# Attention stage: the row sums travel through DRAM instead of TensorE, and x is scaled in a pass of its own, one pair later

## What was changed

The reciprocals of the row sums are stored to a DRAM tensor `den` and read back, broadcast over 64 partitions per head, into one of two `den_rows` buffers; SyncE issues the store, waits until it has landed, and issues the two loads. `spread_den` and its matmuls are gone from TensorE. VectorE copies `mixes` to xT unscaled (`x_out_raw`, at stage 2 of the next pair) and scales it in SBUF at stage 1 of the pair after that (`x_scale`); TensorE's next mix into `mixes` waits for the copy alone. VectorE takes the turned copies of groups 1, 3 and 5 (before: 3 and 5), ScalarE 0, 2 and 4; the two turn banks now simply alternate. The ring slots P1, P2 and P6 are loaded before SyncE waits for the last scores.

```diff
-        BY_DVE = (3, 5)
+        BY_DVE = (1, 3, 5)
...
+            def move_den(m):
+
+                sp.wait_ge(rden_ok, m + 1)
+                sp.dma_start(den[m, :, :, :].rearrange("h t p -> p h t"), rden[:, m % 2, :, :],
+                             allow_slow_non_contiguous=True).then_inc(den_stored, 16)
+                sp.wait_ge(den_stored, 16 * (m + 1))
+                if m >= 2:
+                    sp.wait_ge(x_out, m - 1)
+                for h in range(2):
+                    sp.dma_start(den_rows[m % 2][h * D:(h + 1) * D, :],
+                                 den[m, h, :, :].rearrange("t p -> (t p)")[0:S].unsqueeze(0).to_broadcast([D, S])
+                                 ).then_inc(den_in[m % 2], 16)
...
             for m in range(1, BLOCKS):
                 if m + 1 < BLOCKS:
                     load_pair(m + 1)
+                if m >= 2:
+                    move_den(m - 2)
                 load_v(m)
...
             load_w1(1)
+            move_den(BLOCKS - 2)
 
             sp.wait_ge(bias_ok, 1)
+            for i in (P1, P2, P6):
+                load_slot(0, 0, i, built=0)
             sp.wait_ge(scored, 3 * BLOCKS)
-            for i in (P1, P2, P6, P3, P5):
+            for i in (P3, P5):
                 load_slot(0, 0, i, built=0)
+            move_den(BLOCKS - 1)
...
                     if m:
-                        pe.wait_ge(x_out, m)
+                        pe.wait_ge(x_raw, m)
...
-            def spread_den(m):
-
-                pe.wait_ge(rden_ok, m + 1)
-                pe.wait_ge(*copied(min(NG * (m + 1), ALL - 2)))
-                for t, (q0, nq, _, _) in enumerate(QT):
-                    to = den_bank(m)[:, q0:q0 + nq] if t < QT_N - 1 else mixes[:, S:S + nq]
-                    for h in range(2):
-                        last = nc.tensor.matmul(to[h * D:(h + 1) * D, :], rden[0:nq, m % 2, h, t:t + 1].to_broadcast([nq, D]),
-                                                ident[0:nq, 0:nq], start=True, stop=True)
-                last.then_inc(den_spread, 1)
...
-            def x_out_pair(m):
+            def x_out_raw(m):
+
+                dve.wait_ge(mixed, (m + 1) * NG)
+                for x, q in pieces(m):
+                    last = nc.vector.tensor_copy(x, mixes[:, q])
+                last.then_inc(x_raw, 1)
+
+            def x_scale(m):
+
+                dve.wait_ge(x_raw, m + 1)
+                dve.wait_ge(den_in[m % 2], 32 * (m // 2 + 1))
+                for x, q in pieces(m):
+                    last = nc.vector.scalar_tensor_tensor(out=x, in0=x, scalar=1.0, in1=den_rows[m % 2][:, q],
+                                                          op0=ALU.mult, op1=ALU.mult)
                 last.then_inc(x_out, 1)
...
-                if g == 3 and m >= 1:
-                    x_out_pair(m - 1)
+                if g == 2 and m >= 1:
+                    x_out_raw(m - 1)
+                if g == 1 and m >= 2:
+                    x_scale(m - 2)
```

More of the change, by code:

```diff
@@ L127, in build @@
         h_lo, hl_at, _ = place("h_lo", [PART, 2, FC, TOK], F32R)
-        den_rows = place("den_rows", [PART, S], F32)[0]
         ident, ident_at, _ = place("ident", [PART, PART], F32)
@@ L167, in build @@
         probs = share("probs", [PART, 4, 2, 2 * PART], F32)
+        den_rows = [share("den_rows0", [PART, S], F32)]
         share = region(hl_at, hl_at + h_size)
         probsT = share("probsT", [PART, 4, 4 * PART], F32)
+        den_rows += [share("den_rows1", [PART, S], F32)]
         xT = [x2[0], x2[1], x_last]
@@ L181, in build @@
                    for i in range(2)]
+        den = nc.dram_tensor("den", (BLOCKS, 2, QT_N, PART), F32, kind="Internal").ap()
         def sem(name):
@@ L193, in build @@
         mixed, den_ok, rden_ok = sem("mixed"), sem("den_ok"), sem("rden_ok")
-        den_spread, den_out, x_out = sem("den_spread"), sem("den_out"), sem("x_out")
+        den_stored, den_in, x_raw, x_out = sem("den_stored"), [sem("den_in0"), sem("den_in1")], sem("x_raw"), sem("x_out")
         wg_in, wg_ok, lg_mm, lg_out, lg_T, lg_sb = (sem("wg_in"), sem("wg_ok"), sem("lg_mm"), sem("lg_out"), sem("lg_T"),
@@ L232, in turn_bank @@
         def turn_bank(n):
[L233 to L237, removed]
+            return bank[4 + n % 2]
         def turn_columns(g):
@@ L551, in score @@
                 last.then_inc(scored, 1)
[L553 to L560, removed]
             def turn(n):
@@ L565, in turn @@
                 pe.wait_ge(consts, CONSTS)
-                turn_bank_free(n)
+                if n >= 2:
+                    pe.wait_ge(*copied(n - 2))
                 pe.wait_ge(exped, n + 1)
@@ L612, in stage @@
                     mix(3 * m - 1)
-                if g == 1 and m:
-                    spread_den(m - 1)
                 if g in (3, 5):
@@ L725, in _ @@
             mix(ALL // 2 - 1)
-            spread_den(BLOCKS - 1)
             product(0, 0, 2)
@@ L974, in divide, with pieces @@
                 if m >= 2:
-                    dve.wait_ge(den_spread, m - 1)
+                    dve.wait_ge(den_stored, 16 * (m - 1))
                 nc.vector.reciprocal(rden[:, m % 2, :, :], sums[:, m % 2, :, :]).then_inc(rden_ok, 1)
-            def x_out_pair(m):
+            def pieces(m):
                 b, p = divmod(m, PAIRS)
[L981 to L985, removed]
                 start, end = b * S, (b + 1) * S
@@ L989, in x_out_pair @@
                     stop = min(end, (t + 1) * PAIR)
-                    q = slice(start - b * S, stop - b * S)
-                    last = nc.vector.tensor_tensor(xT[t][:, p, start - t * PAIR:stop - t * PAIR], mixes[:, q],
-                                                   den_rows[:, q], ALU.mult)
+                    yield xT[t][:, p, start - t * PAIR:stop - t * PAIR], slice(start - b * S, stop - b * S)
                     start = stop
+            def x_out_raw(m):
[9 more added lines that the diff above has]
+                                                          op0=ALU.mult, op1=ALU.mult)
                 last.then_inc(x_out, 1)
@@ L1018, in _ @@
             turn_out(ALL - 1)
-            x_out_pair(BLOCKS - 1)
+            x_scale(BLOCKS - 2)
+            x_out_raw(BLOCKS - 1)
+            x_scale(BLOCKS - 1)
             def routing_maximum():
```

## The computation

```python
def _attn_ref(q, k, v):                        # B, H, S, D = 4, 8, 576, 64
    scores = np.matmul(q, k.transpose(0, 1, 3, 2)) / np.sqrt(D)
    scores = np.where(mask, scores + bias[None], -1.0e9)      # causal window of 128, ALiBi slopes
    attn = np.exp(scores - scores.max(-1, keepdims=True))
    attn = attn / (attn.sum(-1, keepdims=True) + 1e-09)
    return np.matmul(attn, v)

def reference(**kwargs):
    x = attn_out.transpose(0, 2, 1, 3).reshape(2304, 512)
    x = _moe_ref(x, w_gate, w1, w2)            # 8 experts, F = 1024, Sinkhorn routing
    return _moe2_ref(x, w_in, w_out)           # h = x @ w_in; (h * cos(h)) @ w_out
```

## Where the time went without the edit

| what | value |
|---|---|
| median of 3 runs (lowest to highest) | 2033.4 us (2032.52 to 2033.69) |
| profiled execution: its own time | 2034.59 us |
| profiled execution: span in the trace | 2032.8 us |
| granted TensorE clock, mean | 0.999 |
| PE busy | 2013.4 us, 99% of the span |
| DVE busy | 993.8 us, 49% |
| ACT busy | 690.7 us, 34% |
| POOL busy | 677.6 us, 33% |
| stretch 40 to 60 us (attention) | PE 20.00, DVE 14.42, ACT 16.06 us busy; DMA share 0.54 |
| stretch 120 to 140 us (attention) | PE 19.18, DVE 14.93, ACT 13.89 us busy; DMA share 0.82 |
| stretch 140 to 160 us (first products) | PE 17.48 us busy; DMA share 0.94 |

### One profiled run, no edit

The page is one execution under the profiler, slowest core; times in us unless marked ns, Lnnn a source line. Parts: engine busy times, 40 slices in busy tenths (PEclk is TensorE's granted clock), DMA queues, the critical chain, the costliest instruction groups (busy, mean ns, idle before and its releaser), DMA issues.

```text
span 2032.8 us, 33080 instructions
## 1 busy us (share of the span) xinstructions
PE 2013.4 (99%) x11030; PEld 1799.4 (89%) x11030; DVE 993.8 (49%) x2054; ACT 690.7 (34%) x1657; POOL 677.6 (33%) x642
## 2 busy tenths in 40 slices
PE   8999999999999999999999999999999999999999
PEld 6778889899899898998998998999989888898998
DVE  6763554553343443433434433434434357766666
ACT  7752122122221221221222222212212354655655
POOL 4456414141422223141424222231414687423210
PEclk9999999999999999999999999999999999999999
DMA  5586654553644644644635545545446578644644
GB/s 161 160 295 258 256 236 160 208 230 153 242 189 179 235 194 172 237 173 193 246 147 231 208 173 223 208 159 237 189 178 258 199 300 305 257 175 192 235 156 155
DMA packets 99147, 424.99 MB, mean 209 GB/s; under 512 B 28432, under 2 KB 28432, under 8 KB 93968
## 3 DMA queue, kind: packets, MB, share of 16 engines
q1 hardware_dynamic: 99088, 424.20, 54.4%
HBM read 386.42 MB, written 37.75 MB: 209 GB/s over the span
## 4 chain that ended last, share of the span: by engine, by line
PE 96%; DVE 2%; issue 1%; ACT 1%; DMA 0%; DVEq 0%; SPq 0%; ACTq 0%
PE bank L636 33%; PE bank L653 31%; PE mix_bank L653 16%; PE mix_bank L636 9%; PE bank L548 2%; PE mix_bank L586 2%; PE bank L569 1%; PE bank L599 1%; DVE h_lo L1179 1%; PE bank L670 0%; PE mix_bank L599 0%; DVE probs L955 0%; DVE h_turn L1165 0%; DVE sums L972 0%; DVE h_gate L1172 0%
## 5 line engine op out<-in xcount | busy, mean ns | idle before, releaser
L636 PE MATMUL bank<-ring,w 128*128 128x384 f32 x3960 | 723.0, 336 | 4.8 <-issue 2.6
L636 PEld LDWEIGHTS bank<-ring,w 128*128 128x128 f32 x3960 | 692.1, 188 | 11.9 <-issue 3.7
L653 PE MATMUL bank<-w,h_hi 128*128 128x512 f32 x1920 | 593.0, 390 | 0.8 <-DVE h_lo L1179 0.8
L813 ACT ACTIVATE h_turn<-bank 128x384 f32<-128x384 f32 x360 | 176.4, 490 | 1025.0 <-PE bank L636 1023.5
L653 PEld LDWEIGHTS bank<-w,h_hi 128*128 128x128 f32 x1920 | 359.4, 188 | 73.3 <-DVE h_lo L1179 1.2
L653 PE MATMUL bank<-w,h_lo 128*128 128x512 f32 x960 | 375.1, 391 | 0.0
L653 PE MATMUL mix_bank<-w,h_hi 128*128 128x512 f32 x960 | 297.2, 391 | 2.9 <-DVE h_lo L1179 2.9
L430 POOL CAST w<-raw 128x512 fp32r<-128x512 f32 x80 | 51.8, 647 | 619.2 <-PE bank L636 619.2
L1085 DVE SCALAR_TENSOR_TENSOR h_lo<-bank,h_hi 128x384 fp32r<-128x384 f32 x288 | 159.5, 554 | 155.5 <-ACT h_hi L818 151.0
L636 PE MATMUL mix_bank<-ring,w 128*128 128x384 f32 x1080 | 216.7, 335 | 0.0
L1108 DVE SCALAR_TENSOR_TENSOR y<-bank,route,y 128x512 f32 x168 | 120.3, 751 | 197.2 <-PE bank L653 195.7
(11 more groups left out here) (111 smaller groups left out, 1757.4 us busy)
## 6 DMA issues: line engine op xcount, KB each, us to landing
ring<-operands SPq DMA_DIRECT2D x420, 768.0 KB, 8.1
operands<-staged SPq DMA_DIRECT2D x42, 768.0 KB, 4.4
raw<-in_wA SPq DMA_DIRECT2D x20, 1024.0 KB, 10.4
raw<-in_wB SPq DMA_DIRECT2D x20, 1024.0 KB, 6.4
k_raw<-in_kT SPq DMA_DIRECT2D x16, 288.0 KB, 2.9
q_raw<-in_qT SPq DMA_DIRECT2D x16, 288.0 KB, 3.3
out<-y SPq DMA_DIRECT2D x18, 256.0 KB, 2.8
vv<-in_v SPq DMA_DIRECT2D x32, 128.0 KB, 2.8
```

The costliest lines, as they stand in the source:

```text
L636: last = nc.tensor.matmul(bank[4 * f + PRODUCT_BANK[i]][:, 0:TOK], w1[:, i, w, c, fs], ring[:, i, x, c, :], start=(c == 0 and s == 0 and i ...
L653: last = nc.tensor.matmul(bank[Y_BANK[SUB * j + n]][:, :], h[:, j, f, ns], w2[:, w, f, :], start=(f == order[0] and s == 0), stop=(f == or ...
L813: nc.scalar.activation(h_turn[:, j, f, :], bank[src][:, 0:TOK], ACT.Copy, scale=scale).then_inc(kept, 1)
```

## Measured

New time over old: 1.0663, so slower.

The changed kernel takes 2168.4 us (median of four runs, 2165.84 to 2172.55) against 2033.55 us before (2032.52 to 2036.25, four runs): a ratio of 1.0663, 95% interval 1.064 to 1.0686, or 134.9 us slower. The forecast had the direction and missed the size by far: +10 us, range 2018 to 2058.

The account below looks back on a forecast made before the run. The prediction took TensorE to bound the attention stage before and SyncE's queue after the change. Fourteen pairs at +0.85 us, less slack, gave +10 us, with the ends about cancelling: 2033.4 + 10 = 2043 us, range 2018 to 2058.

Parts of the forecast that it names:

- TensorE bounds the stage: Attention stage: a pair takes 8.25 us of TensorE, 6.96 without the spread; sixteen pairs would give back 20.6 us.
- SyncE's queue becomes the limit: SyncE's attention loop: store, wait for landing and two loads make it 9.1 us a pair against 8.25 before.
- VectorE changes little: VectorE in attention: two copies of den_rows go, a copy of mixes and one turned copy come; no time given.
- I estimate 5.2 us until it has landed.: SyncE's store of the sums, 1,280 pieces of 4 bytes: 5.2 us to landing, against 3.0 for a 16 KB load.
- the same sum: SyncE's loop: 3.1 + 5.2 + 0.8 = 9.1 us, +0.85 us for each of fourteen pairs, less slack: +10 us.
- the loop's other terms: SyncE's loop beside the landing: 3.1 us of issues for a pair and 0.8 us for two loads.
- ring slots loaded sooner and the last sum about cancel: End of attention: sooner slots win a few us; the last sum, behind five slots, loses about as much at gate logits.
- Its strongest way to the other side: SyncE's store lands in 3.0 us, loop 6.9 us, below TensorE's 6.96; time 2017 us; chance of faster 0.35.

## Looking back

### Why the change made the kernel slower, and what the prediction got right and wrong

The main cause: the row sums are stored to DRAM as 1,280 separate 4-byte pieces that lie beside each other there, and such a store takes about 11 us to land (median of sixteen 11.5 us from the issue to SyncE's next one, 5 KB in all). SyncE issues every load of the attention stage, and it stands for that landing once a pair. Its loop grew from 8.25 to 16.85 us, fifteen times 8.60 = 129 of the 135 us lost. With the same store and wait put into the kernel before, its matmuls kept and nothing reading the sums, it took 2158.43 us against 2035.15; with those pieces 512 bytes apart 2057.67 us. With the trip taken out of the changed kernel (x is then scaled by ones, so only the time counts) it took 2021.05 us.

Point by point:

- The prediction said that TensorE bounds the stage and that a pair needs 6.96 us of it without the spread matmuls, 20.6 us less in all. Right for most pairs: without the trip, they ran at 6.95 us. Only 14.1 us reached the end of the kernel in that run. Some 3.7 went into the first ring slot, for which TensorE stood 5.55 us instead of 1.83; about 3 more went into late pairs, which took 7.79 to 8.68 us.
- It said that SyncE's queue becomes the limit, since it has to wait inside the loop for its own store. Right. Between 20 and 250 us its waits show no scores any more: 134.8 us for the landings, 5.7 us for GpSimd.
- It said that VectorE changes little. Without the trip that held for most pairs and failed in the late ones: there single scaling passes in SBUF, which overlapped tensor operations of GpSimd, took up to 2.14 us where the same shape took 0.56 before, and VectorE was busy for 19.93 of 20 us. With the trip the prediction didn't see that VectorE, standing in order for the returned sums (54.8 us in seven waits between 20 and 130 us), is what hands the delay to ScalarE and TensorE. That road isn't needed for the loss: with the store and its wait added to the kernel before, where nobody waits for returned sums, TensorE stood for the late loads of v and 123.3 us were lost. The whole trip cost the changed kernel 2168.4 - 2021.05 = 147.4 us, some 24 us more; that they are the price of reading the sums back is an inference, as no run tried it alone.
- "I estimate 5.2 us until it has landed." This is the step that failed. It took about 11 us (9.4 to 12.0 in the first nine pairs, 10.2 to 17.1 in the last seven). I had built it from the 3.0 us of a 16 KB load plus a little for more pieces. Stores of the same bytes in 128 pieces of 40 bytes (median 3.3 us) or in 4-byte pieces set apart (median 4.7 us) did stay below 5.2; nothing in the rows before showed a store of adjacent words, and I gave that no tail in the range. With 11.0 in place of 5.2 the same sum is 3.1 + 11.0 + 0.8 = 14.9 us a pair and 2033.4 + 14 x 6.65 = 2126 us.
- The rest of the miss lies mainly in the loop's other terms. The issues around the wait take 4.63 us, not 3.9 (the two broadcast loads take 1.10 us, and the issue of k takes 0.58 us where it took 0.34), and in the late pairs SyncE also waits for operands and has large stores in the queue, so turns there take 16 to 24 us.
- It said that at the end, ring slots loaded sooner and the last sum about cancel. They didn't: the slots came later, not sooner, as they stand in the queue behind the second last store, which took 14.7 us, and TensorE stood 15.48 us before the first product instead of 1.83. The last store, behind five ring slots, took 17.1 us to land, and the gate logits stood 6.83 us for it.
- Its strongest way to the other side was that the store lands in 3.0 us and the time is 2017 us. A store of 128 pieces (its sums arrive in another order, so only the time counts) did land in 3.1 us in many pairs, and the kernel took 2059.0 us. Its turn of 7.9 us still lay above 6.96: the issues took 4.8 us where this branch had 3.9. In late pairs, with waits for GpSimd's operands and 768 KB stores in the same queue, turns took 11.5 us, for which the branch had no term.

The Trainium skill, DMA: Bandwidth & Descriptors, Rules for kernel authors, advises to issue a DMA early and wait for its semaphore late. Here that alone won back 37.4 us of the 134.9: with the wait moved a turn later the kernel still took 2131.0 us, since the loads issued behind the store landed in 8.6 to 10.2 us instead of about 3. The same section says that a strided last dimension becomes one descriptor per element, and the trace agrees: 1,351 packets under 512 bytes around one 5 KB store. At the same number of pieces, though, the landing hangs on their place in DRAM here: 11.4 us side by side, 4.7 us apart (medians).

What stays open: why adjacent words are slow. That the writes of a neighbourhood have to be taken one after another fits the runs (half of them, in neighbourhoods as dense, still took 8.2 to 15.3 us) and isn't shown: no run varied the distance between 4 and 512 bytes, or the order of the pieces, and the runs with half the pieces, with the pieces apart and with the store alone were taken once each. A quick form of the trip, with pieces apart and a late wait together, wasn't tried, nor what the 23.8 us left with 40-byte pieces would be without the operand stores.

### What to carry to other kernels

Before you trade 1.3 us of matmuls for a trip through DRAM, cost the trip as latency in the queue that issues it: a wait for a landing inside the loop of the engine that issues all loads is added to every load behind it. Don't store single words beside each other from many partitions; store one run per partition (or turn the data on chip first, which no run here tried). A wait moved later helps only in part when the transfer itself holds up those behind it, so look at the landing times of its followers.

### What the runs showed of the hardware

- A 5 KB store of 1,280 adjacent 4-byte pieces landed after 10.99 us, of which the last seven show no DMA packet at all. By medians of sixteen stores, from the issue to SyncE's next one, such a store took 11.4 or 11.5 us, the same pieces 512 bytes apart 4.7 us, half of the adjacent ones 9.7 us, the same bytes as 128 pieces of 40 bytes 3.3 us.
- When other transfers were issued behind it, the trace showed the engines busy and the followers late: DMA share 0.91 at 125 GB/s, one issue of 4.97 us, and k landing after 8.6 us instead of 2.9.
- After a gap of 6.32 us TensorE's granted clock stood at 0.50, the lower level of 1.2 GHz, and four transposes took 1.08 us instead of 0.63; over 40 to 60 us the mean was 0.74.
- VectorE's scaling pass in SBUF (128x192, two inputs) took up to 1.96 us where it overlapped tensor operations of GpSimd, and 0.34 or 0.35 us beside an idle GpSimd.
